# Hash units of an attention pipeline moved by one step, in front of the products with the values

### What is the reference?

```python
q_bits = (np.einsum('bhsd,dk->bhsk', q, proj) > 0)      # proj: 64 x 6
k_bits = (np.einsum('bhsd,dk->bhsk', k, proj) > 0)
mask = q_bucket[:, :, :, None] == k_bucket[:, :, None, :]
scores = np.where(mask, scale * np.matmul(q, k.transpose(0, 1, 3, 2)), -1000000000.0)
attn = np.exp(scores - max); attn = attn / (sum + 1e-09)
out = np.matmul(attn, v)
```

### What does the change do?

Two tables are edited. `UNIT_STEPS` says in which step of a pair which unit is run, `PLANES` after which step which bit planes are made. Units 0 and 1 (q) stay in steps 0 and 1. Unit 2 (q's hash) goes from step 2 to step 3, units 3 and 4 (k) from steps 4 and 5 to 5 and 6, unit 5 (k's hash) from step 6 to 7. Planes 0 and 1 go from step 2 to 3, planes 2 and 3 from step 3 to 4, plane 4 from 6 to 7, planes 5 and 6 from 7 to 7 and 8, and plane 7 stays in 8. Within a step a unit is issued before the weighted values, which are in the odd steps. Steps 2 and 4 of a pair become bare by the rule of `bare`, in addition to steps 8 and 10.

```diff
-    UNIT_STEPS = {0: 0, 1: 1, 2: 2, 4: 3, 5: 4, 6: 5}
-    PLANES = {2: (0, 1), 3: (2, 3), 6: (4,), 7: (5, 6), 8: (7,)}
+    UNIT_STEPS = {0: 0, 1: 1, 3: 2, 5: 3, 6: 4, 7: 5}
+    PLANES = {3: (0, 1), 4: (2, 3), 7: (4, 5), 8: (6, 7)}
```

### What did one profiled run look like?

How to read it: one execution, slowest core, us unless ns; L and a number is a source line. 1 busy time by engine, 2 the same in 40 slices (tenths; PEclk the granted TensorE clock), 3 DMA queues, 4 the chain that set the end, 5 groups by cost and what they waited for, 6 DMA issues and landing times.

```text
span 904.3 us, 13577 instructions
## 1 busy us (share of the span) xinstructions
PE 878.1 (97%) x4970; PEld 767.0 (85%) x4970; DVE 375.7 (42%) x724; ACT 414.9 (46%) x716; POOL 364.2 (40%) x284
## 2 busy tenths in 40 slices
PE   7899999999987999999999999999999999999997
PEld 6677667776756899999999999998988999999896
DVE  6777777767647222222222222213333333333222
ACT  5877777777742233434434343413443233233222
POOL 6352433224401357776564655598662101000000
PEclk9999999999998899999999999999999999999999
DMA  6754475545330236665756544454522101000000
GB/s 167 177 133 121 113 181 123 124 93 126 114 117 10 64 121 198 202 217 170 222 180 204 153 138 156 141 185 133 165 77 76 45 24 33 25 0 0 36 1 36
DMA packets 67830, 103.98 MB, mean 115 GB/s; under 512 B 32788, under 2 KB 34836, under 8 KB 67764
## 3 DMA queue, kind: packets, MB, share of 16 engines
q1 hardware_dynamic: 52672, 72.75, 28.6%
q0 software_dynamic: 5488, 15.51, 5.5%
q10 hardware_dynamic: 9604, 14.88, 5.0%
HBM read 64.61 MB, written 20.81 MB: 94 GB/s over the span
## 4 chain that ended last, share of the span: by engine, by line
PE 92%; DVE 3%; issue 1%; ACT 1%; DMA 1%; POOL 1%; SPq 0%; ACTq 0%; POOLq 0%; DVEq 0%
PE psS L998 16%; PE psS L1150 15%; PE psS L1165 10%; PE psS L843 8%; PE psS L1016 8%; PE psV L872 7%; PE psT L857 6%; PE psV L1165 5%; PE psV L1016 4%; PE psM L1016 4%; PE psT L1031 1%; PE psM L803 1%; PE psT L977 1%; PE psM L797 1%; PE psV L881 1%
## 5 line engine op out<-in xcount | busy, mean ns | idle before, releaser
L586 POOL TENSOR_TENSOR W<-staged,W 128x1024 fp32r<-128x1024 f32 x80 | 191.7, 2398 | 127.0 <-ACT W L1662 108.3
L998 PE MATMUL psS<-xT_hi,W 128*128 128x416 f32 x512 | 142.3, 359 | 1.1 <-DVE xT_lo L1437 1.1
L1150 PE MATMUL psS<-x2T_hi,W 128*128 (+1 forms) x512 | 132.5, 340 | 0.0
L1237 DVE TENSOR_REDUCE psS<-psS 128x1 f32<-128x768 f32 x96 | 92.6, 964 | 36.6 <-PE psS L843 34.1
L1580 ACT ACTIVATE prob<-psS,exp_arg 128x768 f32<-128x768 f32 x96 | 95.7, 997 | 15.4 <-DVE exp_arg L1242 14.6
L1443 DVE SCALAR_TENSOR_TENSOR hT_lo<-psS,hT_hi 128x416 fp32r<-128x416 f32 x64 | 37.9, 592 | 155.8 <-ACT hT_hi L1655 155.8
L1150 PEld LDWEIGHTS psS<-x2T_hi,W 128*128 128x128 f32 x512 | 93.0, 188 | 5.2 <-POOL W L586 0.4
L843 PE MATMUL psS<-W 128*128 128x384 f32 x384 | 92.0, 361 | 3.7 <-ACT prob L1580 1.7
L998 PEld LDWEIGHTS psS<-xT_hi,W 128*128 128x128 f32 x512 | 92.8, 188 | 2.4 <-issue 1.2
L1532 DVE TENSOR_TENSOR g_sb<-psS,sig 128x384 f32<-128x384 f32 x64 | 35.7, 558 | 138.7 <-ACT sig L1764 138.7
L843 PEld LDWEIGHTS psS<-W 128*128 128x128 f32 x384 | 62.2, 188 | 36.0 <-issue 30.8
(11 more groups left out here) (265 smaller groups left out, 1416.4 us busy)
## 6 DMA issues: line engine op xcount, KB each, us to landing
staged<-in_moe_w SPq DMA_DIRECT2D x64, 512.0 KB, 3.6
ys_dram<-x_sb ACTq DMA_DIRECT2D x68, 208.0 KB
W<-q_parts SPq DMA_DIRECT2D x15, 384.0 KB, 5.0
W<-k_hi SPq DMA_DIRECT2D x15, 384.0 KB, 5.4
staged<-in_moe_w_in SPq DMA_DIRECT2D x8, 512.0 KB, 3.9
staged<-in_moe_w_out SPq DMA_DIRECT2D x8, 512.0 KB, 3.6
v_raw<-in_v SPq DMA_DIRECT2D x8, 384.0 KB, 3.2
x_dram<-x_sb SPq DMA_DIRECT2D x2, 1536.0 KB, 7.0
```

The source lines that it names most:

```text
L586: nc.gpsimd.tensor_tensor(W[:, at + BLOCK:at + BLOCK + CH], staged[:, n % 2], W[:, at:at + CH].bitcast(F32), ALU.subtract).then_inc(s_spli ...
L998: mm = nc.tensor.matmul(psS[:, 0, f % 2, 0:TM], W[:, at:at + P], x[:, t % 2, c], start=c == 0 and n == 0, stop=c == DC - 1 and n == 2)
L1150: mm = nc.tensor.matmul(psS[:, 0, f % 2, 0:GN], W[:, at:at + P], x[:, bass.ds(buf + c * GN, GN)], start=c == 0 and n == 0, stop=c == DC - ...
L1237: nc.vector.tensor_reduce(neg_max(o)[:, 0:1], psS[:, o, :, 0:HALF], mybir.AxisListType.XY, ALU.max, negate=True).then_inc(s_stat, 1)
```

### How long did it take before?

| what | before |
|---|---|
| median of 3 runs | 906.27 us (905.23 to 906.39) |
| the profiled execution: its own time | 906.06 us |
| its span | 904.3 us |
| granted TensorE clock, mean | 0.991 |
| PE busy | 878.1 us (97%) |
| DVE busy | 375.7 us (42%) |
| ACT busy | 414.9 us (46%) |
| POOL busy | 364.2 us (40%) |

### Did it help?

The kernel now needs 3.6% more time.

| what | before | after |
|---|---|---|
| median | 905.88 us (905.23 to 906.39, 6 runs) | 939.25 us (934.78 to 941.10, 6 runs) |
| ratio | | 1.0358, 95% interval 1.0344 to 1.0373 |
| profiled execution: its own time | 906.06 us | 935.30 us |
| its span | 904.3 us | 933.5 us |
| granted TensorE clock, mean | 0.991 | 0.979 |

What follows compares the result with a forecast made beforehand. The prediction took TensorE, with no idle time to speak of in the attention stage, as the bound. It summed 906.3 - 4.2 + 5.6 + 11.9 = 919.6, rounded to 919 us, with a range of 903 to 926 us.

Steps and rivals of the forecast that it cites:

- wait for k's last transfer: Step 10 of each pair: k's second turning 2.5 us later leaves TensorE waiting 1.7 us, 7 x 1.7 = 11.9 us.
- k's first turning unit (unit 3) waits for bit planes 2 and 3: Unit 3 needs the planes' PSUM bank and would start roughly 0.8 us before they are ready, 7 x 0.8 = 5.6 us.
- one switch of weight shape per hash unit: Hash directly before weighted values: switch of about 0.2 us paid once, hash section probably 0.1 shorter; 14 x 0.3 = 4.2 us saved.
- The spare time of 0.6 us: Before the change, k's last transfer lands at 161.1 and the scores needing it start at 161.70, so 0.6 us is spare.
- the lower end: Step 10's wait was put at about 1.7 to 2.2 us a pair; 1.7 taken, as v's transfer overlaps less.
- The forecast's way to the faster side: k's transfers land in time, planes are ready for unit 3, only saved switches remain: 902 us; faster by over 0.2%: chance 0.17.

Runs made afterwards that it cites:

- side by side: Against the kernel before: hash units in steps 3 and 7 directly before the weighted values, k's turning units in steps 4 and 5, planes by fours; 906.45 us, ratio 1.0011.
- apart: Same steps and planes with k in time, but hash units issued before the six transposes, so 64-column sections don't touch; 906.59 us, ratio 1.0012 against the kernel before.
- the fastest version with k in time: Kernel before with hash units in steps 3 and 7, v and raw k loads after step 10's scores, first preparation unchanged; 905.05 us, ratio 0.9991.

### Why the forecast had the way right and the size wrong

The forecast was 919 us (its terms add up to 919.6), that is 13 us slower; measured was 939.25 us, 33 us slower, outside the range of 903 to 926. The main cause, which the forecast named, is the one-step delay of k's second turning unit (unit 4 of the six that prepare the next pair of heads): TensorE then waits 20.5 us in seven pairs for k's last transfer, and runs at half clock behind most of these waits. With that one unit delayed, and only k's hash unit moved besides, the kernel took 933.6 us, against 908.2 without the delay; with both hash units moved and k in time it took 906.5 us.

The terms, as the profiled executions have them (29.2 us in all; the medians are 33.4 us apart):

| term | forecast | measured |
|---|---|---|
| wait for k's last transfer | +11.9 | 20.5 - 1.1 = +19.4 |
| half clock behind it | not named | +8.5 |
| k's first turning unit (unit 3) waits for bit planes 2 and 3 | +5.6 | 6.2 - 1.3 = +4.9 |
| one switch of weight shape per hash unit | -4.2 | not measured by itself; what is left: 29.2 - 32.8 = -3.6 |

- The wait for k was mis-sized, in both of its parts. The forecast put k's preparation 2.5 us later and the scores that need it "slightly sooner", with 0.6 us to spare before. The distance from the end of unit 4 to the moment when TensorE is free for these scores was 11.4 us before in six of seven pairs; after the change it is 8.1 to 8.2 us in all seven (in the pair shown after, unit 4 ends at 167.52 us and the weighted values before the scores at 175.67). The need came nearer by 3.3 us: the 0.8 us gained ahead of the unit had been taken off the supply but not off the demand. The chain from unit 4 through ScalarE, GpSimd and the transfers to the first score was 11.0 to 11.1 us in four of the six pairs before, so 0.3 to 0.4 us had been to spare. Now it is 10.8 to 11.0 us in five pairs, which against 8.15 us leaves their waits of 2.67 to 2.82 us. The first wait is 3.04 us (1.13 before), and the longest, 3.79 us, is the one with the transfer of 5.57 us.
- The spare time of 0.6 us was also a misreading. It took 4.8 us for the last transfer's landing, the median of the pair's two (4.4 and 5.2 us). The last one landed at 161.45 us, and the scores started at 161.70; between landing and first score lie 0.25 to 0.29 us in each of the seven waits after. In that pair nothing was to spare:

```profile
160.14 1.44 PE psV L872 x8
161.58 0.12 issue
161.70 0.94 PE psS L843 x4
```

- The forecast took the lower end, 1.7 of 1.7 to 2.2 us, because v's transfer would overlap less. With the loads of v and raw k taken out of the way, the last k_lo of a pair still took 4.57 to 5.08 us to land and the waits still summed to 19.6 us.
- The clock was missing altogether: the sum had no term for it. From the first score after the wait to the weighted values TensorE needs 2.9 us at full clock. After the seven waits it took 2.9, 4.3, 2.9, 4.5, 5.4, 4.5 and 4.3 us: 8.5 us too long, in five of seven pairs, with a granted clock of 0.50 in the stretch behind the longest wait. A filler of 7 products in the waits brought the mean clock from 0.979 back to 0.992 and the median from 939.25 to 925.4 us, though it adds work; 9.4 of the 11.2 us between the two profiled executions lie in the attention stage, near the 8.5. The changed kernel's executions spread from 934.8 to 941.1 us at clocks of 0.979 to 0.976, so the clock's share differs from one execution to the next. The Trainium skill, TensorE: Matmul & The Clock Gate, HAM oscillation, describes this pattern: a loop that waits some 3 to 5 us for a transfer in every round comes back at half clock in every round. The trace agrees in five rounds of seven; four of those five waits were 2.67 to 2.82 us, shorter than the 3 to 5 us there.
- The wait of unit 3 for planes 2 and 3 was right: forecast 0.8 us a pair, measured 0.81 to 0.83 in six pairs; the first pair had it before the change too. With the four planes made together it went, and the profiled execution was 3.1 us shorter, the median 8.1.
- The saved switch exists, but not where the forecast put half of it. The hash section itself stays at 0.80 us (0.1 less was forecast); with it in front, the weighted values take 1.29 instead of 1.44 us, and the four scores of q's old hash step 0.71 us behind transposes instead of 0.90 behind the hash section, 0.3 us together. The Trainium skill, TensorEngine Tiling (Array Packing), Key Properties, says that a change of the tiling mode drains the engine. The profile gives the two weight shapes as 128*128 and 128*64, and a cost on entering and on leaving the 64-column section agrees; that this cost is a drain no run shows.
- With k in time, little of the 4.2 us reached the total: both orders, side by side and apart, took about 906.5 us. With k's transfers issued first as well, an undisturbed pair took 30.0 us side by side, 30.2 apart and 30.3 before, so about half of the promised 0.6 us a pair was kept. The rest went mostly into unit 3's wait for the planes (0.16 us) and into a step too short for the softmax (0.19 us at the transposes behind it); what was kept was lost again in the first pair, the last pair and one late transfer.
- The forecast's way to the faster side, k's transfers landing in time after all for 902 us, had no support in any run: the fastest version with k in time took 905.05 us, and the kernel before beside it 905.78.

### What carries over to other kernels?

When a producer is moved by a step, count the distance from its end to its consumer before and after, in one frame, and compare it with the length of the chain between them; what is gained ahead of the producer shortens that distance as well. A wait that recurs in every round on TensorE costs more than its length: look at the length of the groups behind it, and at the granted clock there, before the sum is closed. A median over two transfers is not the landing of the last one, and only the last one ends the wait. A step with little work on the bottleneck engine may be what gives the softmax or a transfer its time, so a saving in it shows only as far as the next chain has spare.

### What did the runs show of the hardware?

- In the changed kernel, idle stretches of TensorE of 2.67 to 3.79 us left it at half clock in five cases of seven, for 3 to 5 us of work (granted clock 0.50); the two others, 2.69 and 3.04 us, didn't. With the filler of 7 products, gaps of 0.7 to 1.4 us left it at 1.00 each time.
- The product of the 128x128 float32 identity with itself costs 0.234 us and shows as two records (x14 for 7 products). A float32 transpose of the same size takes 0.11 us (six in 0.66 us) and shows as one record, so the one is no measure of the other.
- Issuing half of k's transfers from GpSimd's queue, some 2 us sooner, changed the landing of the seven pairs' k_lo transfers (192 KB) from 4.3 to 5.6 us after issue into 6.7 to 8.0.
- Between the landing of the last transfer that TensorE waited for and its first product lay 0.25 to 0.29 us, in all seven waits of the changed kernel.
